# Scores of chunks 1 to 3, constants in two transfers, and the order of the weight loads in a fused attention and two-expert-layer kernel

### What does this kernel compute?

```python
# attention: q, k, v are (4, 8, 768, 64); a state per head decays by gamma
for t in range(S):
    state = gamma[None, :, None, None] * state + np.einsum('bhd,bhe->bhde', k[:, :, t], v[:, :, t])
    y[:, :, t] = scale * np.einsum('bhd,bhde->bhe', q[:, :, t], state)
x = y.transpose(0, 2, 1, 3).reshape(3072, 512)
# first expert layer: phi (512, 32), w1 (8, 512, 1024), w2 (8, 1024, 512)
logits = x @ phi
d = softmax(logits, over the 3072 tokens)
slot_input = (d.T @ x).reshape(8, 4, 512)
slot_out[e] = np.maximum(slot_input[e] @ w1[e], 0.0) @ w2[e]
x = softmax(logits, over the 32 slots) @ slot_out
# second layer: w_in (512, 2048), w_out (2048, 512)
h = x @ w_in
return (h * sigmoid(1.702 * h)) @ w_out
```

### What was edited?

- Scores of rows 2 and 3 are computed in their own step and no longer a step ahead; row 4's scores are computed in step 3, ahead of y from the chunk. From row 5 on all is as before. For rows 1 and 2 VectorE stores the state ahead of the next row's probabilities.
- The constants `small` come in two transfers: columns up to `C_KT` (identity, ones and the like) by SyncE behind `qtab`, the rest by ScalarE. The four `phi` transfers are issued by ScalarE, once the first row's q and k have landed.
- Of the 16 w1 transfers, 13 (before: 15) are spread among the rows, two follow the last row at once, and the last is cut into two halves.
- Six (before: two) w2 halves come in two pieces each, and each piece is issued as soon as its own part of the memory is free.

```diff
-        W2_PIECED = {(1, 1), (2, 0)}
+        W2_PIECED = {(0, 0), (0, 1), (1, 1), (2, 0), (2, 1), (3, 0)}
...
+            sp.dma_start(small[:, 0:C_KT], small_d[:, 0:C_KT]).then_inc(const_in, 16)
             sp.dma_start(ring[1][:, 1024:QKV], qkv[1][:, 1024:QKV]).then_inc(kv_in[1], 16)
-            for j in range(2):
-                for c in range(2):
-                    sp.dma_start(phis[64 * c:64 * c + 64, 2 * j:2 * j + 2, :],
-                                 phi[64 * j:64 * j + 64, 2 * c:2 * c + 2, :]).then_inc(phi_in, 16)
             load(2)
             load(3)
             for g in range(RING, TILES):
                 load(g)
-                for i in range(((g - 4) * 15 + 19) // 20, ((g - 3) * 15 + 19) // 20):
+                for i in range((g - 4) * 13 // 20, (g - 3) * 13 // 20):
                     load_w1(i)
-            sp.wait_ge(statesum_done, 5 * B - 2)
-            load_w1(15)
+            load_w1(13)
+            load_w1(14)
+            def queries_used(g):
+                b, c = divmod(g, CH)
+                sp.wait_ge(scores_ready, 2 * g + 2)
+                sp.wait_ge(qd_ready, 5 * b + c)
+
+            def load_w1_half(k):
+                sp.dma_start(w1a[:, E - 1, k], w1[E - 1][:, k]).then_inc(w1_in[E // 2 - 1], 16)
...
+            queries_used(TILES - 4)
+            load_w1_half(2)
+            sp.wait_ge(statesum_done, 5 * B - 2)
+            load_w1_half(3)
+            queries_used(TILES - 3)
+            load_piece(0, 0, 0)
+            sp.wait_ge(slin_done, B - 1)
+            load_piece(2, 1, 0)
             sp.wait_ge(statesum_done, 5 * B - 1)
-            load_w2(0, 0)
+            load_piece(0, 0, 1)
+            queries_used(TILES - 2)
+            load_piece(0, 1, 0)
             sp.wait_ge(statesum_done, 5 * B)
-            load_w2(0, 1)
+            load_piece(0, 1, 1)
             load_piece(1, 1, 0)
+            queries_used(TILES - 1)
+            load_piece(3, 0, 0)
             sp.wait_ge(probs_ready, 2 * TILES)
             load_piece(2, 0, 1)
             sp.wait_ge(yT_done, TILES)
-            load_w2(3, 0)
             load_piece(1, 1, 1)
             load_w2(1, 0)
+            load_piece(3, 0, 1)
             sp.wait_ge(l_done, TILES)
             sp.wait_ge(xpose_done, TILES)
             load_piece(2, 0, 0)
             sp.wait_ge(slin_done, B)
-            load_w2(2, 1)
+            load_piece(2, 1, 1)
...
-                if g > 1 and not last:
+                if g > 3 and not last:
                     scores(g + 1)
+                if 1 < g < 4:
+                    scores(g)
...
-                    pe.wait_ge(small_in, 16)
+                    pe.wait_ge(const_in, 16)
                     pe.wait_ge(phi_in, 64)
...
-                if g == 1:
-                    scores(2)
+                if g == 3:
+                    scores(4)
                 y_from_chunk(g)
...
-            act.dma_start(small[:], small_d).then_inc(small_in, 16)
+            act.dma_start(small[:, C_KT:C_ALL], small_d[:, C_KT:C_ALL]).then_inc(small_in, 16)
+            act.wait_ge(qkv_in[0], 16)
+            for j in range(2):
+                for c in range(2):
+                    act.dma_start(phis[64 * c:64 * c + 64, 2 * j:2 * j + 2, :],
+                                  phi[64 * j:64 * j + 64, 2 * c:2 * c + 2, :]).then_inc(phi_in, 16)
...
-                if g == 0:
-                    store_state(0)
+                if g < 3:
+                    store_state(g)
                 if g + 1 < TILES:
                     probabilities(g + 1)
...
-                if c < CH - 1 and g > 0:
+                if c < CH - 1 and g > 2:
                     store_state(g)
```

More of the change, by code:

```diff
@@ L179, in build @@
         small_in = sem("small_in")
+        const_in = sem("const_in")
         qtab_in = sem("qtab_in")
@@ L647, in first_half @@
             def first_half(g):
-                pe.wait_ge(w1_in[g], 64)
+                pe.wait_ge(w1_in[g], 80 if g == E // 2 - 1 else 64)
                 for k in range(KT):
@@ L1098, in running_max @@
             def running_max(b):
+                if b == 0:
+                    dve.wait_ge(const_in, 16)
                 dve.wait_ge(tmaxT_done, b + 1)
```

### What did one profiled run look like?

How to read it: one execution, slowest core, us unless ns; L and a number is a source line. 1 busy time by engine, 2 the same in 40 slices (tenths; PEclk the granted TensorE clock), 3 DMA queues, 4 the chain that set the end, 5 groups by cost and what they waited for, 6 DMA issues and landing times.

```text
span 445.2 us, 10537 instructions
## 1 busy us (share of the span) xinstructions
PE 431.5 (97%) x4352; PEld 375.8 (84%) x4352; DVE 247.9 (56%) x434; ACT 215.7 (48%) x429; POOL 248.3 (56%) x316
## 2 busy tenths in 40 slices
PE   8799999999999999999999999999999999999995
PEld 8688787878743256787899999999999999999995
DVE  1435645545371067899564747464646464646563
ACT  1234343243413056785666565656565656565651
POOL 2544435244010003998488686868686868686860
PEclk9999999999999999999999999999999999999999
DMA  8999999998899997000010101010101010101011
GB/s 290 408 414 394 405 391 416 364 415 305 298 421 422 419 414 290 1 24 24 2 49 1 49 0 50 1 49 1 49 1 49 0 49 1 49 0 49 2 49 47
DMA packets 15199, 74.13 MB, mean 167 GB/s; under 512 B 1968, under 2 KB 2096, under 8 KB 8496
## 3 DMA queue, kind: packets, MB, share of 16 engines
q1 hardware_dynamic: 15008, 73.21, 41.4%
q10 hardware_dynamic: 144, 0.25, 0.2%
HBM read 67.16 MB, written 6.29 MB: 165 GB/s over the span
## 4 chain that ended last, share of the span: by engine, by line
PE 81%; DMA 9%; DVE 6%; SPq 1%; ACT 1%; issue 0%; DVEq 0%
PE bank L844 45%; DMA ring<-in_qkv_dram 9%; PE bank L748 5%; PE bank L480 4%; PE bank L508 4%; PE bank L652 3%; PE bank L696 3%; PE bank L770 3%; PE bank L829 3%; PE bank L533 2%; PE bank L494 2%; DVE glo L1252 2%; DVE wtlo L1247 2%; PE bank L542 1%; DVE wlo L1241 1%; PE bank L523 1%
## 5 line engine op out<-in xcount | busy, mean ns | idle before, releaser
L990 ACT ACTIVATE z<-bank 128x512 f32<-128x512 f32 x95 | 56.8, 598 | 97.2 <-PE bank L748 97.2
L904 ACT ACTIVATE ghi<-z 128x512 fp32r<-128x512 f32 (+2 forms) x177 | 93.4, 573 | 3.1 <-POOL z L452 2.5
L844 PE MATMUL bank<-wthi,ghi 128*128 128x256 f32 x320 | 90.6, 283 | 0.0
L844 PE MATMUL bank<-wtlo,ghi 128*128 128x256 f32 x320 | 90.6, 283 | 0.0
L844 PE MATMUL bank<-wthi,glo 128*128 128x256 f32 x320 | 90.6, 283 | 0.0
L1265 DVE TENSOR_TENSOR glo<-z,ghi 128x384 fp32r<-128x384 f32 x80 | 47.6, 595 | 76.6 <-POOL z L452 76.6
L449 POOL TENSOR_TENSOR z<-z 128x256 f32<-128x256 f32 x80 | 85.8, 1072 | 6.3
L844 PE MATMUL bank<-wlo,ghi 128*128 128x256 f32 x240 | 68.0, 283 | 0.0
L844 PE MATMUL bank<-whi,ghi 128*128 128x256 f32 x240 | 68.0, 283 | 0.0
L844 PE MATMUL bank<-whi,glo 128*128 128x256 f32 x240 | 68.0, 283 | 0.0
L1270 DVE TENSOR_TENSOR glo<-z,ghi 128x512 fp32r<-128x512 f32 x80 | 58.9, 736 | 15.6 <-ACT ghi L904 15.6
(11 more groups left out here) (149 smaller groups left out, 687.9 us busy)
## 6 DMA issues: line engine op xcount, KB each, us to landing
ring<-in_qkv_dram SPq DMA_DIRECT2D x18, 1024.0 KB, 8.0
w1a<-in_w_dram SPq DMA_DIRECT2D x16, 1024.0 KB, 9.9
w<-in_w_dram SPq DMA_DIRECT2D x14, 1024.0 KB, 9.5
out_dram<-ot SPq DMA_DIRECT2D x24, 256.0 KB, 2.3
ring<-in_qkv_dram SPq DMA_DIRECT2D x8, 512.0 KB, 6.9
win<-in_w_in_dram SPq DMA_DIRECT2D x4, 1024.0 KB, 15.2
wraw<-in_w_out_dram SPq DMA_DIRECT2D x8, 512.0 KB, 16.5
w<-in_w_dram SPq DMA_DIRECT2D x4, 512.0 KB, 8.6
```

The source lines that it names most:

```text
L844: last = pe.matmul(to, left, right, start=(opens and f == 0 and i == 0), stop=(f == HP - 1 and i == 2), skip_group_check=True)
L904: return nc.scalar.activation(dst, src, ACT.Copy)
L990: nc.scalar.activation(z[n % 4][:, 0:4, :].rearrange("p a t -> p (a t)"), bank[:, 0, :], ACT.Gelu_apprx_sigmoid).then_inc(gated, 1)
```

### How long did it take before?

| | us |
|---|---|
| median of 3 runs | 445.74 (445.31 to 446.06) |
| profiled execution, its own time | 447.32 |
| its span in the trace | 445.2 |
| TensorE busy in the span | 431.5 (97%) |
| VectorE busy | 247.9 (56%) |
| ScalarE busy | 215.7 (48%) |
| GpSimd busy | 248.3 (56%) |

### What was predicted before the run?

It took TensorE and the single queue streaming q, k, v and w1 as both almost fully loaded. Rows ending 3.9 us sooner, less 0.3 us for late w2, gave 3.6 us net: 442.1 us, range 440.4 to 445.0.

### Faster or slower?

Change in run time: +1.2%.

The changed kernel takes 450.97 us (449.57 to 452.63) against 445.52 us for the kernel before (the median now of four runs): ratio 1.0116, 95% interval 1.0092 to 1.0139. It is slower by 1.2%, some 5 us, where 3.6 us less was forecast. The execution that was profiled took 451.66 us.

A forecast was written before the change was run, and what follows sets the result against it.

The forecast's parts named there:

- fewer waits for rows: At the scores, TensorE's seven row waits total 5.2 us; removing or shrinking six ends the rows 3.9 us sooner.
- a late w2: Behind the rows, TensorE waits for w2 that comes late; 0.3 us taken off the gain.
- the strongest way to the other side: Phi lands after first logits read it at 12.87 us, w2 halves too late: 446.5 us; slower by over 0.2%: 0.11.
- Scores of rows 2 and 3 in their own step: In the early steps, work already ready fills the waits for rows 2 and 3 (0.81 and 1.24 us): about 2.0 us.
- Fewer w1 transfers between the rows: Two 1 MB w1 transfers go behind the last row, shrinking four later row waits of 2.5 us: 1.9 us counted.
- The dip of the queue filled: At the rows' end, w1 and w2 fill most of 3.5 us unused transfer time, moving later transfers forward.

### Why was the prediction wrong?

**The main cause of the loss is that phi lands too late.** In the changed kernel ScalarE issued it only after the first row's q and k had landed, from 5.4 to 7.9 us, it landed by about 16.2 us, and TensorE, ready for its first logits at about 12.5 us, stood still for 3.82 us. With that one wait of ScalarE removed from the changed kernel, so that phi is issued at the start, the kernel took 445.63 us, and the ratio to the kernel before went from 1.0116 to 0.9996 (0.9982 to 1.0010): the late phi accounts for all of the loss, some 5.3 us. With phi's move put alone into the kernel before, the ratio was 1.0162 (1.0115 to 1.0209), 452.75 us. With phi issued by SyncE and the constants still split it was 1.0016 (0.9998 to 1.0034), so the split of the constants is not the cause.

**How 3.8 us became 5.** Behind the idle stretch TensorE ran at the lower of its two clock levels (1.2 and 2.4 GHz): 0.50 was granted from 16 to 21 us, and full speed again from 22 us. The instructions from the first logits to the next y from the state took 6.15 us there, and 3.74 us with phi issued at the start: 2.4 us more. The late steps also freed the row buffers late, so SyncE issued the sixth row (row 5) at 21.05 us in place of 17.59 in the kernel before, and the queue moved 259 GB/s from 20 to 30 us in place of 416. Hardly any of it was won back: the last y from the state started at 116.83 us, 5.8 us later than in the trace with phi issued at the start (111.03). Against the kernel before (115.03 us in the trace that the forecast was read from) it is only 1.8 us, because the rest of the change had brought the rows forward. Then w2 came late by two waits, 2.4 us together.

**The step that failed: the sum had no term for phi.** The forecast was 3.9 us from fewer waits for rows, less 0.3 us for a late w2. It named a late phi, together with a late w2, as the strongest way to the other side, priced both at 446.5 us, 0.8 us more than before, gave slower a chance of 0.11, and counted phi as nothing in the sum. The mechanism was seen and its size was wrong: late phi alone cost some 5.3 us. The row that the prediction quoted for it held the warning: in the kernel before, the first logits already start after 0.22 us of idle time put down to "issue", at 12.87 us, while phi's last transfer, issued at 6.1 us, needs 6.6 us or more to land. So phi had next to no slack. The trace of the kernel before has the scores of the first row start at 5.98 us, as soon as that row is there, and the four issues of phi take 2.54 us. By these numbers the last issue would start at about 7.9 us and land, with 6.6 to 7.6 us, at 14.5 to 15.5 us, 1.6 to 2.6 us behind its reader; that sum was not made. In the changed kernel the last was issued at 7.2 us and the slowest of the four took 9.0 us, and the low clock came on top.

**Where a second issuing engine helps.** The Trainium skill, "DMA: Bandwidth & Descriptors", section "Issuing engines are not separate DMA queues", says that transfers started by different engines run on the same 16 DMA engines and interleave, and that only time on the issuing sequencer is saved. This case's traces fit that: without phi SyncE came to the third row (row 2) at 4.50 us in place of 6.78, and phi itself was no quicker to land, 5.9 to 9.0 us when ScalarE issued it behind the first row and 6.6 to 7.6 us from SyncE in the kernel before. Why the longest grew to 9.0 us was not tried by itself.

**The forecast gain of 3.6 us was not there either.** With phi issued at the start, the rest of the change is level with the kernel before (0.9996). The prediction's sum, term by term:

- Scores of rows 2 and 3 in their own step, which should fill the waits for these rows, 2.0 us: the waits were moved and not removed. With phi issued at the start and w1 and w2 loaded in the old order, the waits for rows 2 and 3 are gone, but four later rows wait, 0.40, 1.03, 0.26 and 2.04 us, 3.7 us together, where the kernel before has 2.5 and 1.2 us of waits for later rows in its two traces. From 10 to 100 us the queue moved 400 GB/s in all three traces: it was full, with a DMA share of 0.99 to 1.00, so as long as the same w1 transfers went between them the rows could not come much sooner. The kernel took 445.65 us, ratio 1.0001 (0.9976 to 1.0026).
- Fewer w1 transfers between the rows, 1.9 us: with the new order and phi issued at the start, the waits for rows fell to 1.1 us in the trace. But the terms were sized on one trace, of an execution that took 447.32 us. A second trace of the kernel before, at 445.69 us, has 3.6 us of waits for rows instead of 5.2, and its rows end 1.6 us sooner.
- The dip of the queue filled, 3.5 us of transfer time: the dip did fill (409 GB/s in place of 316 from 100 to 120 us, phi issued at the start in both, only the weight order different). But two thirds of those bytes, 1.2 of 1.9 MB, had only been moved there: between the rows the queue fell from 397 to 382 GB/s. The prediction counted the dip as unused time and did not ask what the queue would do without the w1 transfers taken from ahead of it. Both weight orders are level with the kernel before, so this part gave nothing that can be measured.
- w2 a little late, 0.3 us: matmuls waited 1.33 us for it in the trace with phi issued at the start. The 0.7 us that the prediction took for a wait of TensorE was one of a weight load alone; no matmul stood still for w2 in the two traces of the kernel before.

How far w2 holds the rest of the change at zero is not settled. From the last y from the state to the second layer it is 47.8 us in both traces of the kernel before, and 49.4 us in that of the changed kernel with phi issued at the start: its rows end 2.4 us sooner than in the second trace of the kernel before, 1.6 us of that is given back there, 1.33 of it in the wait for w2, and 0.8 us is left, which lies within the intervals. But these are single traces, and the end of the rows differs by 1.4 us between two traces of the same work. Leaving out the last w2 transfer (1 MB) brought 0.9990 (0.9976 to 1.0005) against 0.9996, far less than the 2.5 us that the transfer takes; a wait of 0.53 us for the transfer ahead of it stayed. So the lateness of that one transfer is not the whole answer.

### What carries over to other kernels?

Before a small load is moved behind another one, add its issue time and its time to landing, and compare the sum with when its first reader wants it; idle time that the trace puts down to "issue" in front of an instruction that waits on a DMA semaphore can be a load that lands only just then, as phi did, and has no slack. Where the queue that brings the rows is full, a wait taken away at one row can come back at a later one, so ask which of the two sets the pace before waits are added up as a gain. A dip in a transfer queue is only worth filling with bytes that do not leave a hole where they came from, so compare the bytes of the whole stretch and not of the dip. Terms of 1 to 2 us should not be sized on one trace when its execution is not near the median.

### What did the runs show of the hardware?

An idle stretch of 3.8 us on TensorE cost 2.4 us more behind it, in matmuls at a lower granted clock (0.50 from 16 to 21 us): y from the chunk took 1.98 us in place of 1.09, and in the kernel before with phi's move alone, behind an idle stretch of 3.9 us, scores took 2.08 us in place of 1.16. Four transfers of 16 KB, issued by ScalarE while 1 MB rows were under way from SyncE, took as long to land as a row did: 5.9 to 9.0 us, against a median of 7.5 us for rows; issued by ScalarE at the start they took 5.8 to 6.5 us.
